# Weight sums of a Strassen-form product moved from GpSimd to VectorE, and a last tile in contiguous halves

### Which function is being tuned?

```python
def _attn_ref(x, f_logit, lower_bound):            # x, f_logit: (2, 6080, 256)
    B, S, D = x.shape
    sig = 1.0 / (1.0 + np.exp(-f_logit))
    f = lower_bound[None, None, :] + (1.0 - lower_bound[None, None, :]) * sig
    i = 1.0 - f
    h = np.zeros((B, D), dtype=np.float32)
    y = np.zeros_like(x)
    for t in range(S):
        h = f[:, t] * h + i[:, t] * x[:, t]
        y[:, t] = h
    return y.astype(np.float32)

def _moe_ref(x, w_in, w_out):                      # x: (12160, 256), w_in: (256, 2048), w_out: (2048, 256)
    h = x @ w_in
    relu6 = np.clip(h + 3.0, 0.0, 6.0)
    g = h * relu6 / 6.0
    return (g @ w_out).astype(np.float32)

def reference(**kwargs):                           # output: (12160, 256) float32
    attn_out = _attn_ref(x, f_logit, lower_bound)
    return _moe_ref(attn_out.reshape(B * S, D), w_in, w_out)
```

### Which lines change?

Three things change. First, for the Strassen weights the sums `S1`, `S2` and `S4` (`sum_weights`) and their rests (`rest_of_sums`) move from GpSimd to VectorE: the sums at i = 6, 8, 10, the rests by single blocks at i = 9, 11 and 20 to 25; ScalarE rounds the sums at i = 8, 10, 12 in place of 13, 15, 19. Second, GpSimd makes the fourth sum `S3` before the first tile's operands and writes it over the raw `A11` block; the wait for the plain part's use of the rounded `A11` moves to ScalarE's rounding, now at i = 19, 26 and in q = 0. ScalarE waits for the first rest of `S3` ahead of its first copy to `h_sb`, and its sigmoid `make_sig(1, 1)` moves from i = 27 to q = 1. Third, in the last tile the two halves are contiguous 512 tokens in place of runs of four; its last eight second-matmul products go in the order C11, C22, C12, C21, ScalarE makes all four closing copies, and the stores are one of the second half and two of the first half. The parts left out of the diff only pass `t` in place of `n` to the helpers, or drop two semaphores.

```diff
--- before.py
+++ after.py
@@ -25,6 +25,9 @@
 HEAD_ORDER = (C11, C22, C21, C12)
 UNITS = 4
 FIRST, SECOND = 0, 1
+SUMS_AT = (6, 8, 10)
+SUM_ROUNDS_AT = (8, 10, 12)
+SUM_RESTS_AT = (9, 11, 20, 21, 22, 23, 24, 25)
 
 
 def build(nc, x, z, lb, w_in, w_out, y):
...
@@ -173,6 +174,9 @@
                 return h_sb[:, at].rearrange("p j (c m) -> p j c m", m=P)
             return w_in_raw[:, at.start - 2:at.stop - 2]
 
+        def group_of(j):
+            return next(i for i, at in enumerate(GROUPS) if at.start <= j < at.stop)
+
         def one_block(j):
             return slice(j, j + 1)
 
...
@@ -189,23 +193,26 @@
         def head_bank(s, n):
             return (x_ps[:, 0, 0:n], x_ps[:, 1, 0:n], z_ps[:, 0:n], v_ps[:, 0:n])[s]
 
-        def runs(row, h, n):
-            return row[:, 0:2 * n].rearrange("p (r h e) -> p r h e", h=2, e=RUN)[:, :, h, :]
-
-        def packed(row, n):
-            return row[:, 0:n].rearrange("p (r e) -> p r e", e=RUN)
-
-        def state_half(k, h, n):
-            return runs(x_sb[:, k], h, n)
-
-        def source_of(o, n):
+        def run(t):
+            return RUN if t < TILES - 1 else half_span(t)
+
+        def runs(row, h, t):
+            return row[:, 0:2 * half_span(t)].rearrange("p (r h e) -> p r h e", h=2, e=run(t))[:, :, h, :]
+
+        def packed(row, t):
+            return row[:, 0:half_span(t)].rearrange("p (r e) -> p r e", e=run(t))
+
+        def state_half(k, h, t):
+            return runs(x_sb[:, k], h, t)
+
+        def source_of(o, t):
             if o == A11_B11:
-                return state_half(0, FIRST, n)
+                return state_half(0, FIRST, t)
             if o == A12_B21:
-                return state_half(1, FIRST, n)
+                return state_half(1, FIRST, t)
             if o == S4_B22:
-                return state_half(1, SECOND, n)
-            return packed({S1_T1: t_a, S2_T2: t_b, S3_T3: t_c, A22_T4: t_a}[o], n)
+                return state_half(1, SECOND, t)
+            return packed({S1_T1: t_a, S2_T2: t_b, S3_T3: t_c, A22_T4: t_a}[o], t)
 
         def pair(j):
             return slice(2 * j, 2 * j + 2)
...
@@ -285,18 +292,20 @@
             for t in range(TILES):
                 if t + 2 < TILES:
                     load_next(t + 2)
-                n = 2 * half_span(t)
+                n = half_span(t)
                 if t < TILES - 1:
                     sp.wait_ge(y_copied[FIRST], K * (t + 1))
                     sp.wait_ge(y_copied[SECOND], K * (t + 1))
-                    sp.dma_start(tokens_of(y, t), y_sb[:, :, 0:n]).then_inc(y_stored, 16)
-                else:
-                    for d in range(K):
-                        sp.wait_ge(y_copied[FIRST], K * t + d + 1)
-                        sp.wait_ge(y_tail_copied[d], d + 1)
-                        sp.dma_start(tokens_of(y, t)[:, d], y_sb[:, d, 0:n]).then_inc(y_tail_stored, 16)
+                    sp.dma_start(tokens_of(y, t), y_sb[:, :, 0:2 * n]).then_inc(y_stored, 16)
+                else:
+                    sp.wait_ge(y_copied[SECOND], K * (t + 1))
+                    sp.dma_start(tokens_of(y, t)[:, :, n:2 * n], y_sb[:, :, n:2 * n]).then_inc(y_tail_stored, 16)
+                    sp.wait_ge(y_copied[FIRST], K * t + 1)
+                    sp.dma_start(tokens_of(y, t)[:, 0, 0:n], y_sb[:, 0, 0:n]).then_inc(y_tail_stored, 16)
+                    sp.wait_ge(y_copied[FIRST], K * (t + 1))
+                    sp.dma_start(tokens_of(y, t)[:, 1, 0:n], y_sb[:, 1, 0:n]).then_inc(y_tail_stored, 16)
             sp.wait_ge(y_stored, 16 * (TILES - 1))
-            sp.wait_ge(y_tail_stored, 16 * K)
+            sp.wait_ge(y_tail_stored, 16 * 3)
 
         @block.gpsimd
         def _(pool):
...
@@ -305,36 +314,18 @@
                 nc.gpsimd.tensor_tensor(w7_lo[:, j, 0:4], raw_of(one_block(j))[:, 0],
                                         w7_hi[:, j, 0:4].bitcast(F32), ALU.subtract).then_inc(w4_ready[j], 1)
 
-            def sum_weights(i):
-                at = GROUPS[i]
-                raw, to = raw_of(at), w7_raw[:, at]
-                for j in range(at.start, at.stop):
-                    pool.wait_ge(w_in_loaded[j], 16)
-                nc.gpsimd.tensor_tensor(to[:, :, S1_T1], raw[:, :, 2], raw[:, :, 3], ALU.add).then_inc(w_sums_ready, 1)
-                pool.wait_ge(w_sums_ready, 3 * i + 1)
-                nc.gpsimd.tensor_tensor(to[:, :, S2_T2], to[:, :, S1_T1], raw[:, :, 0],
-                                        ALU.subtract).then_inc(w_sums_ready, 1)
-                pool.wait_ge(w_sums_ready, 3 * i + 2)
-                nc.gpsimd.tensor_tensor(to[:, :, S4_B22], raw[:, :, 1], to[:, :, S2_T2],
-                                        ALU.subtract).then_inc(w_sums_ready, 1)
-
-            def rest_of_sums(i):
-                at = GROUPS[i]
-                pool.wait_ge(w_sums_hi_ready, i + 1)
-                nc.gpsimd.tensor_tensor(w7_lo[:, at, 4:7], w7_raw[:, at, 4:7], w7_hi[:, at, 4:7].bitcast(F32),
-                                        ALU.subtract).then_inc(w_sums_lo_ready, 1)
-
             def make_s3(i):
                 at = GROUPS[i]
                 raw = raw_of(at)
-                pool.wait_ge(head_up_done, F + 2 * at.stop)
-                nc.gpsimd.tensor_tensor(w7_raw[:, at, S3_T3], raw[:, :, 0], raw[:, :, 2],
-                                        ALU.subtract).then_inc(w_s3_ready, 1)
+                for j in range(at.start, at.stop):
+                    pool.wait_ge(w4_ready[j], 1)
+                pool.wait_ge(w_sums_ready, 3 * (i + 1))
+                nc.gpsimd.tensor_tensor(raw[:, :, 0], raw[:, :, 0], raw[:, :, 2], ALU.subtract).then_inc(w_s3_ready, 1)
 
             def rest_of_s3(i):
                 at = GROUPS[i]
                 pool.wait_ge(w_s3_hi_ready, i + 1)
-                nc.gpsimd.tensor_tensor(w7_lo[:, at, S3_T3], w7_raw[:, at, S3_T3], w7_hi[:, at, S3_T3].bitcast(F32),
+                nc.gpsimd.tensor_tensor(w7_lo[:, at, S3_T3], raw_of(at)[:, :, 0], w7_hi[:, at, S3_T3].bitcast(F32),
                                         ALU.subtract).then_inc(w_s3_lo_ready, 1)
 
             def rest_of_head_op():
...
@@ -370,58 +361,53 @@
...
             rest_of_w4(1)
             rest_of_w4(2)
-            for j in range(5):
-                rest_of_w_out(j)
+            rest_of_w_out(0)
+            rest_of_w_out(1)
+            rest_of_w_out(2)
+            rest_of_w_out(3)
+            rest_of_w_out(4)
             rest_of_head_op()
-            for j in range(5, BLOCKS):
-                rest_of_w_out(j)
-            sum_weights(0)
-            sum_weights(1)
-            rest_of_sums(0)
+            rest_of_w_out(5)
+            rest_of_w_out(6)
+            make_s3(0)
+            rest_of_w_out(7)
+            make_s3(1)
+            make_s3(2)
             for t in range(TILES):
                 make_t1(t)
                 rest_of_op(t, A11_B11)
-                if t == 0:
-                    rest_of_sums(1)
                 rest_of_op(t, S1_T1)
-                if t == 0:
-                    sum_weights(2)
                 make_t2(t)
                 rest_of_op(t, A12_B21)
                 rest_of_op(t, S4_B22)
                 rest_of_op(t, S2_T2)
-                if t == 0:
-                    rest_of_sums(2)
                 make_t3(t)
                 make_t4(t)
                 if t == 0:
-                    make_s3(0)
+                    rest_of_s3(0)
                 rest_of_op(t, S3_T3)
                 rest_of_op(t, A22_T4)
                 if t == 0:
-                    rest_of_s3(0)
-                    make_s3(1)
                     rest_of_s3(1)
-                    make_s3(2)
                     rest_of_s3(2)
 
         @block.scalar
...
@@ -444,7 +430,8 @@
             def round_s3(i):
                 at = GROUPS[i]
                 act.wait_ge(w_s3_ready, i + 1)
-                nc.scalar.copy(w7_hi[:, at, S3_T3], w7_raw[:, at, S3_T3]).then_inc(w_s3_hi_ready, 1)
+                act.wait_ge(head_up_done, F + 2 * at.stop)
+                nc.scalar.copy(w7_hi[:, at, S3_T3], raw_of(at)[:, :, 0]).then_inc(w_s3_hi_ready, 1)
 
             def round_w_out(j):
                 act.wait_ge(w_out_loaded[j], 16)
...
@@ -464,7 +451,9 @@
                     act.wait_ge(t3_ready, t + 1)
                 else:
                     act.wait_ge(t4_ready, t + 1)
-                nc.scalar.copy(packed(operand_hi(t, o), n), source_of(o, n)).then_inc(op_hi_ready[o], 1)
+                if t == 1 and o >= HEAD_PRODUCTS:
+                    act.wait_ge(w_s3_lo_ready, len(GROUPS))
+                nc.scalar.copy(packed(operand_hi(t, o), t), source_of(o, t)).then_inc(op_hi_ready[o], 1)
 
             def copy_p1(q, n):
                 act.wait_ge(p1_ready, q + 1)
...
@@ -571,10 +560,8 @@
                     make_sig(0, 0)
                 if i == 10:
                     make_sig(0, 1)
-                if i == 13:
-                    round_sums(0)
-                if i == 15:
```

(84 more changed lines are left out.)

### What does the profiler show before the change?

The page is one execution under the profiler, slowest core; times in us unless marked ns, Lnnn a source line. Parts: engine busy times, 40 slices in busy tenths (PEclk is TensorE's granted clock), DMA queues, the critical chain, the costliest instruction groups (busy, mean ns, idle before and its releaser), DMA issues.

```text
span 1004.8 us, 12906 instructions
## 1 busy us (share of the span) xinstructions
PE 990.6 (99%) x4372; PEld 821.4 (82%) x4372; DVE 823.4 (82%) x1170; ACT 710.8 (71%) x1208; POOL 222.0 (22%) x154
## 2 busy tenths in 40 slices
PE   8999999999999999999999999999999999999997
PEld 6877888888888888888888888888888888888886
DVE  6898898887898888788788789788878878887665
ACT  5756667767767777777776777777777777677665
POOL 2488024003113111211401311311121140131000
PEclk8999999999999999999999999999999999999999
DMA  6203002102100110110110110011011011001001
GB/s 246 80 0 102 22 22 64 48 14 64 42 22 23 41 63 22 43 63 6 59 46 17 64 43 22 22 42 64 21 42 64 4 61 42 1 1 42 1 1 43
DMA packets 13522, 42.38 MB, mean 42 GB/s; under 512 B 1424, under 2 KB 2192, under 8 KB 13456
## 3 DMA queue, kind: packets, MB, share of 16 engines
q1 hardware_dynamic: 13456, 41.56, 12.2%
HBM read 29.10 MB, written 12.45 MB: 41 GB/s over the span
## 4 chain that ended last, share of the span: by engine, by line
PE 94%; DVE 4%; ACT 1%; issue 1%; DMA 0%; SPq 0%; DVEq 0%
PE y_ps L946 16%; PE y_ps L947 16%; PE y_ps L948 16%; PE x_ps L928 8%; PE x_ps L929 8%; PE x_ps L930 8%; PE v_ps L928 4%; PE v_ps L930 4%; PE v_ps L929 4%; PE z_ps L930 2%; PE z_ps L929 2%; PE z_ps L928 2%; PE y_ps L910 1%; PE y_ps L911 1%; PE y_ps L912 1%; DVE g_lo L786 1%
## 5 line engine op out<-in xcount | busy, mean ns | idle before, releaser
L724 DVE TENSOR_TENSOR g_lo<-g,g_hi 128x512 fp32r<-128x512 f32 (+1 forms) x352 | 271.9, 773 | 45.8 <-ACT g_hi L501 45.1
L946 PE MATMUL y_ps<-g_hi,w_out_hi 128*128 128x512 f32 (+1 forms) x704 | 274.2, 389 | 1.6 <-DVE g_lo L724 1.6
L947 PE MATMUL y_ps<-g_lo,w_out_hi 128*128 128x512 f32 (+1 forms) x704 | 273.3, 388 | 0.0
L948 PE MATMUL y_ps<-g_hi,w_out_lo 128*128 128x512 f32 (+1 forms) x704 | 273.2, 388 | 0.0
L501 ACT CAST g_hi<-g 128x512 fp32r<-128x512 f32 (+1 forms) x352 | 209.0, 620 | 16.9 <-DVE g L719 16.7
L946 PEld LDWEIGHTS y_ps<-g_hi,w_out_hi 128*128 128x128 f32 x704 | 132.1, 188 | 31.0 <-ACT y_sb L511 2.3
L948 PEld LDWEIGHTS y_ps<-g_hi,w_out_lo 128*128 128x128 f32 x704 | 132.1, 188 | 26.7
L947 PEld LDWEIGHTS y_ps<-g_lo,w_out_hi 128*128 128x128 f32 x704 | 132.2, 188 | 26.4
L492 ACT ACTIVATE g<-z_ps,half 128x512 f32<-128x512 f32 (+1 forms) x88 | 60.5, 687 | 57.6 <-DVE z_ps L702 56.4
L492 ACT ACTIVATE g<-v_ps,half 128x512 f32<-128x512 f32 (+1 forms) x88 | 60.4, 687 | 55.7 <-DVE v_ps L714 55.7
L708 DVE TENSOR_TENSOR h_sb<-v_ps,h_sb 128x512 f32<-128x512 f32 (+1 forms) x88 | 60.5, 688 | 34.7 <-PE v_ps L930 33.4
(11 more groups left out here) (152 smaller groups left out, 1860.9 us busy)
## 6 DMA issues: line engine op xcount, KB each, us to landing
z_sb<-in_z SPq DMA_DIRECT2D x21, 512.0 KB, 3.5
x_sb<-in_x SPq DMA_DIRECT2D x21, 512.0 KB, 4.4
out_y<-y_sb SPq DMA_DIRECT2D x9, 1024.0 KB, 4.2
w_out_raw<-in_w_out SPq DMA_DIRECT2D x8, 256.0 KB, 6.9
w_in_raw<-in_w_in SPq DMA_DIRECT2D x6, 256.0 KB, 6.3
out_y<-y_sb SPq DMA_DIRECT2D x3, 512.0 KB, 2.6
z_sb<-in_z SPq DMA_DIRECT2D x2, 480.0 KB, 4.1
x_sb<-in_x SPq DMA_DIRECT2D x2, 480.0 KB, 4.2
```

The source lines that it names most:

```text
L724: nc.vector.tensor_tensor(g_lo[:, u, 0:n], g[:, u, 0:n], g_hi[:, u, 0:n].bitcast(F32), ALU.subtract).then_inc(g_lo_ready[u], 1)
L946: nc.tensor.matmul(out, w_out_hi[:, f, at], g_hi[:, u, 0:n], start=opens, stop=False)
L947: nc.tensor.matmul(out, w_out_hi[:, f, at], g_lo[:, u, 0:n], start=False, stop=False)
L948: return nc.tensor.matmul(out, w_out_lo[:, f, at], g_hi[:, u, 0:n], start=False, stop=closes)
```

### How fast was the old version?

| what | value |
|---|---|
| time, median of 3 runs | 1006.11 us (1005.99 to 1008.08) |
| profiled execution: time, span | 1006.84 us, 1004.8 us |
| granted TensorE clock, mean | 0.996 |
| PE (TensorE matmuls) busy | 990.6 us, 99% |
| VectorE (DVE) busy | 823.4 us, 82% |
| ScalarE (ACT) busy | 710.8 us, 71% |
| GpSimd (POOL) busy | 222.0 us, 22% |
| VectorE, GpSimd busy in 60 to 70 us | 10.00 us, 6.59 us |
| VectorE, GpSimd, PE busy in 70 to 80 us | 9.88 us, 8.08 us, 8.06 us |
| PE busy in 980 to 990, 990 to 1005 us | 10.00 us, 9.18 us |

### Did it help?

Run time stayed within half a per cent, down by 0.44%.

The changed kernel takes 1002.04 us (median of 5 runs, 1001.76 to 1002.81); the ratio to the kernel before is 0.9956, 95% interval 0.9945 to 0.9967. The profiled execution took 1002.81 us with a span of 1000.6 us, against 1006.84 us and 1004.8 us before.

What follows compares the result with a forecast made beforehand. TensorE, busy 99% of the span, was taken to bound the kernel, so only its few idle places could be won; 1.5 + 1.3 - 0.5 + 2.2 = 4.5 us takes 1006.1 to 1001.6 us, range 999.8 to 1003.8.

Steps and rivals of the forecast that it cites:

- The long wait in the plain part: TensorE's 1.7 us wait on `g_lo`, after a VectorE rest slowed beside GpSimd, nearly goes: 1.5 us gained.
- The copy to `h_sb`: TensorE's 1.6 us wait on this copy shrinks as the sigmoid comes later and the sums earlier: 1.3 us gained.
- The added VectorE work: Nine sums and eight rests, about 8 us, five of it in 38 to 53 us; charged 0.5 us of TensorE time.
- the strongest way to the other side: Added VectorE work in 38 to 53 us outruns the four-bank lead, costing 5 us or more: 1006.5 us; slower 0.04.
- The tail: Last tile: the `g_lo` wait vanishes (1.6 us), last copy saves 0.3, half-sized last store 0.3: 2.2 us gained.
- The 1.6 us wait: TensorE's wait on `g_lo` at the tail vanishes, as the last products start with those whose `g_lo` is ready.
- The other 0.6 us: At the tail, one whole ScalarE copy in place of two halves saves 0.3 us; a last store of half the bytes, 0.3.

### Why was the prediction right, with terms that missed both ways?

The forecast was 1001.6 us and the measured median 1002.04 us. The main cause of the outcome is shown: GpSimd's instructions held up VectorE's in the plain part, VectorE's lag stalled TensorE in 72 to 82 us, and taking that work away gave 2.9 us. The new order of the last eight products gave 1.9 us, an earlier copy to `h_sb` 1.0 us, and the work added to VectorE took 1.6 us back. That the sum came so near is in part luck: the forecast was 1.4 us too low on the first of these gains, 0.3 us too high on each of the next two, and 1.1 us too low on what the work added to VectorE costs.

**The long wait in the plain part, forecast at 1.5 us, gave 2.9 us.** The mechanism was right and the term too small. Before, VectorE did this (start us, us):

```profile
57.41 1.47 DVE L678 TENSOR_SCALAR z_sb<-z_sb,lb_minus_one 128x960 f32<-128x960 f32 x1
...
60.23 2.81 DVE L691 TENSOR_TENSOR_SCAN x_sb<-z_sb,carry,x_sb 128x480 f32<-128x480 f32 x1
```

and GpSimd this:

```profile
59.72 2.29 POOL L324 TENSOR_TENSOR w_lo<-w_raw,w_hi 128x768 fp32r<-128x768 f32 x1
```

The scan ends at 63.04 us, 1.03 us after GpSimd's rest ended at 62.01 us. The VectorE rest that started at 69.80 us and took 2.54 us ended 0.55 us after GpSimd's rest of 3.57 us did (71.79 us); in the changed kernel, with GpSimd idle, it took 0.68 us. The same two VectorE instructions as above read there, with GpSimd idle too,

```profile
60.27 0.71 DVE L659 TENSOR_SCALAR z_sb<-z_sb,lb_minus_one 128x960 f32<-128x960 f32 x1
...
62.10 1.20 DVE L672 TENSOR_TENSOR_SCAN x_sb<-z_sb,carry,x_sb 128x480 f32<-128x480 f32 x1
```

So a held-up VectorE instruction does nearly all of its work once GpSimd's has ended: 1.03 us of 1.20, 0.55 us of 0.68. The Trainium skill, "SBUF — State Buffer", section "Who interferes with whom", says that a VectorE instruction with two SBUF inputs contends with a GpSimd one that reads SBUF, and that the port pair they share is an exclusive lock, so that one of the two waits and the ports are not divided between them. The durations above agree, and so does the gate that started in the kernel before at 69.20 us, which reads one of its inputs from PSUM, beside GpSimd's rest:

```profile
69.20 0.68 DVE L780 SCALAR_TENSOR_TENSOR g<-g,x_ps 128x512 f32<-128x512 f32 x1
```

Two SBUF inputs are not the only case here: the `z_sb` instruction above has one tensor as input and took 1.47 us beside GpSimd against 0.71 us. With five GpSimd subtractions added to the changed kernel at the old places, 2.5 us of the time came back (1004.57 us), 2.3 us of it as stalls in 76 to 84 us. The term was too small because only the 1.7 us in the list of waits was counted. The next three `y_ps` products were late as well, and each late matmul and the one behind it start about 0.1 us later than the idle time in brackets tells; start to start the cluster cost 2.9 us.

**The copy to `h_sb`, forecast at 1.3 us, gave 1.0 us (start to start 1.86 before, 0.84 after).** The mechanism was right and the size was not. The copy stood in ScalarE's queue behind a sigmoid of 1.06 us and a rounding of a fourth sum that GpSimd made late. The rounding, and GpSimd's sum that it needs, in the kernel before:

```profile
97.63 0.50 ACT L447 CAST w_hi<-w_raw 128x384 fp32r<-128x384 f32 x1
```

```profile
96.46 1.02 POOL L331 TENSOR_TENSOR w_raw<-w_in_raw 128x384 f32<-128x384 f32 x1
```

The sigmoid ended at 97.73 us and the sum at 97.48 us, so either of them alone kept the rounding back. Moving the sigmoid alone in the kernel before left the time as it was (ratio 1.0003, 0.9993 to 1.0012), as ScalarE then waited 0.72 us for the sum. Making the sums early with the sigmoid left in place was not run; by the two ends it could not have brought the rounding forward either. The change moves both, and its fourth sums are made 40 us earlier. What the forecast missed is what came next: ScalarE now waits 0.25 us for VectorE's last gate ahead of its last rounding of `g`, and the copy comes behind that, so TensorE still waits 0.57 us where 0.3 us was forecast.

**The added VectorE work, charged at 0.5 us, cost 1.6 us.** The prediction named as the strongest way to the other side that the added work outruns TensorE's lead; that did happen in small. In the changed kernel VectorE is already late at 43 us behind two instructions that GpSimd held up, and the first three sums stand ahead of the next gate:

```profile
39.45 2.14 DVE L785 TENSOR_TENSOR g_lo<-g,g_hi 128x448 fp32r<-128x448 f32 x1
41.52 1.77 DVE L719 TENSOR_TENSOR w_lo<-w_in_raw,w_hi 128x512 fp32r<-128x512 f32 x1
43.21 0.41 DVE L727 TENSOR_TENSOR w_raw<-h_sb 128x256 f32<-128x256 f32 x1
43.66 0.42 DVE L729 TENSOR_TENSOR w_raw<-w_raw,h_sb 128x256 f32<-128x256 f32 x1
44.12 0.42 DVE L732 TENSOR_TENSOR w_raw<-h_sb,w_raw 128x256 f32<-128x256 f32 x1
44.46 0.61 DVE L779 SCALAR_TENSOR_TENSOR g<-g,v_ps 128x448 f32<-128x448 f32 x1
44.99 0.62 DVE L785 TENSOR_TENSOR g_lo<-g,g_hi 128x448 fp32r<-128x448 f32 x1
```

From 43.21 to 44.46 us is 1.25 us, and TensorE's product at 45.76 us, which needs this `g_lo`, had 1.35 us of idle time before it; the kernel before lost 0.3 us at that place. The sums took what was estimated (0.41 to 0.56 us each, 4.6 us together). The eight rests did not: with 0.3 to 0.55 us each in the forecast they took 0.54 to 1.58 us, 8.3 us together, as five of them took over 1 us beside GpSimd, so the added work was 12.9 us and not 8; the list of waits has none of TensorE between 46 and 96 us, so no stall there shows it. What failed is the comparison of totals: 4 us of idle VectorE time at the end of a stretch don't pay for work placed at its start, ahead of the idle time. With the sums put back on GpSimd this stall went back to 0.3 us, but the kernel took 1002.12 us, since TensorE then lost 1.1 us in 76 to 83 us. Moving VectorE's sums to i = 8, 9 and 10 alone made it slower (1004.37 us), partly because ScalarE then waited 2.29 us for them; a place that costs less was not found.

**The tail, forecast at 2.2 us, gave 1.9 us.** The 1.6 us wait vanished as forecast; with the slow step behind it that is 1.9 us, and 0.15 us came back in the tiles between, which also stands in the run with the last tile left as before and whose cause stays open. The new order, with ScalarE's four whole copies, does this by itself: with the runs of four tokens and the old store shape kept, the stretch to the last matmul was 899.51 us against 899.48 us. The other 0.6 us (a shorter last copy and a smaller last store) came to 0.03 us. The copy's half is right: the last copy ended 0.93 us after the last matmul's modelled end before, and 0.62 us after it now. The store's half did not show: from there to the end it is 3.4 us, 3.1 us before. The changed kernel's DMA over 985 to 1001 us, in 40 slices:

```profile
DMA  0200000000000000000000000000008999996000
GB/s 0 41 0 0 0 0 0 0 0 0 0 0 0 0 0 0 0 0 0 0 0 0 0 0 0 0 0 0 0 0 338 410 410 394 399 410 261 0 0 0
```

and that of the kernel before over 985 to 1005 us:

```profile
DMA  0000010000000000000000000000000199389600
GB/s 0 0 0 0 0 33 0 0 0 0 0 0 0 0 0 0 0 0 0 0 0 0 0 0 0 0 0 0 0 0 0 57 434 410 148 344 426 279 0 0
```

Before there was a dip to 148 GB/s between the two stores. Now products and copies of the last tile follow each other so closely that 1.05 MB go out in one stretch at about 400 GB/s, and the last store, half as large, stands in line behind the others. With the new order and the old two stores it was 3.7 us, so the smaller and earlier stores are worth the 0.3 us of the forecast (4.41 us against 4.72 us behind the last matmul's start). What the forecast left out is that the new order lengthens this last stretch by 0.6 us, as the last copies and so their stores come closer together.

Together: 2.9 + 1.0 - 1.6 = 2.3 us in the plain part, 0.3 us more there that lie before 39 us, where both kernels run the same instructions, and 1.9 us at the tail, less 0.15 us in between and 0.2 us at the start, make the 4.2 us between the two profiled spans. The terms that were too small and too large nearly cancel.

### What carries over to other kernels?

Where VectorE and GpSimd share the elementwise work, price each GpSimd instruction by what it does to VectorE beside it: a VectorE instruction with two SBUF inputs here ended 0.8 to 0.9 of its own duration after GpSimd's, so long GpSimd instructions belong where VectorE has slack. Work added to a nearly full engine is to be laid against the lag at the very place where it goes, not against the idle time of the whole stretch. And to know what an instruction costs its neighbour, look at what the neighbour would wait for next if it were gone: here two causes ended within 0.25 us of each other, and only moving both freed the copy.

### What did the runs show of the hardware beyond that?

TensorE's granted clock dips early in each of the eight traces, and the dip's place and length differ between executions of nearly the same instructions. Rows of one slice each (us from the start, busy times of PE, PEld, DVE, ACT and POOL, then the clock as a share of 2.4 GHz, the DMA share and GB/s): in the trace of the kernel before the clock stood at 0.50, so at 1.2 GHz, from 11 to 17 us, and over 8 to 20 us the rows of the kernel before and of the one with only the new order in the last tile are

```profile
8.00:20.00 12.00, 9.09 (x29) 7.16 (x30) 8.44 (x10) 7.00 (x14) 5.27 (x4) 0.72 1.00 379
```

```profile
8.00:20.00 12.00, 8.60 (x33) 7.30 (x34) 9.39 (x12) 7.99 (x15) 5.83 (x4) 0.86 1.01 376
```

In the second the clock was low from 9.3 to 12.7 us only. From the first product of `x_ps` to the second `y_ps` product of v = 1 it took 12.08 us (9.34 to 21.42 us), and 13.35 us in the kernel before (9.10 to 22.45 us). The length alone doesn't decide: in the run with the last tile left as before the clock was low just as briefly, but from 15 to 18.4 us, and it took 13.17 us. The start of the first product differs as well, from 9.10 to 9.69 us. The code up to there is the same in all these kernels, and the second `y_ps` product of v = 1 starts anywhere from 21.42 to 23.06 us, so up to 1.6 us (0.16%) between two executions arises here, as much as some of the effects looked for; it is why the stretches of the traces above are trusted more than medians that lie 1 us apart.
